# The fourth tile's ramp and two gates change places with the second tile's split in a Strassen-style two-layer MLP kernel

## The edit

In ScalarE's program the ramp of C21 comes before the high part of C12 in every group. In VectorE's program the gates of C21 and C22 come before the low part of C12, which then stands ahead of the low part of C21. The first and the last group keep their order on ScalarE.

```diff
@@ ScalarE, in every group G @@
                 make_ramp(C22, G)
                 if 0 < G < LAST:
                     split_gated(C11, G)
-                    split_gated(C12, G)
                 make_ramp(C21, G)
-                if G == 0:
+                if G < LAST:
                     split_gated(C12, G)
             split_gated(C21, LAST)
             split_gated(C12, LAST)
@@ VectorE, in every group G @@
                 if G > 0:
                     gate(C21, G - 1)
-                    if G == 1:
-                        split_gated(C12, 0)
                     gate(C22, G - 1)
+                    split_gated(C12, G - 1)
                     split_gated(C21, G - 1)
                 aside(G, 0)
                 seed_u4(G)
...
                 if 0 < G < LAST:
                     split_gated(C11, G)
-                    split_gated(C12, G)
             split_gated(C11, LAST)
             gate(C21, LAST)
```

## The computation

```python
qn = q / (norm(q, axis=1) + 1e-6)        # q, k, v: (1, 6016, 256)
kn = k / (norm(k, axis=1) + 1e-6)
a = softmax(kn.T @ qn / tau)             # 256 x 256
x = v @ a                                # 6016 x 256
h = x @ w_in                             # 256 -> 2048
x = (h * clip(h + 3, 0, 6) / 6) @ w_out  # 2048 -> 256
h = maximum(x @ w_in2, 0)
out = (h * h) @ w_out2
```

## Where the time went without the edit

| | |
|---|---|
| time, median of 3 runs | 1038.56 us (1038.0 to 1039.75) |
| profiled execution, its own time | 1037.87 us |
| profiled execution, its span | 1036.1 us |
| TensorE matmul busy | 1026.4 us, 99% |
| VectorE busy | 784.3 us, 76% |
| ScalarE busy | 668.6 us, 65% |
| GpSimd busy | 148.9 us, 14% |
| chain that ended last | TensorE 96%, VectorE 2%, ScalarE 1% |
| granted TensorE clock, mean | 0.999 of full speed |

### Profiler output for the unedited kernel

How to read it: one execution, slowest core, us unless ns; L and a number is a source line. 1 busy time by engine, 2 the same in 40 slices (tenths; PEclk the granted TensorE clock), 3 DMA queues, 4 the chain that set the end, 5 groups by cost and what they waited for, 6 DMA issues and landing times.

```text
span 1036.1 us, 13634 instructions
## 1 busy us (share of the span) xinstructions
PE 1026.4 (99%) x4640; PEld 862.8 (83%) x4640; DVE 784.3 (76%) x1203; ACT 668.6 (65%) x1125; POOL 148.9 (14%) x173
## 2 busy tenths in 40 slices
PE   9999999999999999999999999999999999999997
PEld 8978788888888888888998878888888888888997
DVE  6888977877877877777877787777787787787765
ACT  7877666666766666666667666665665665565654
POOL 4579400000000000100166720000000000000000
PEclk9999999999999999999999999999999999999999
DMA  9821101000101101111012201011003003100101
GB/s 338 265 78 41 42 21 45 17 11 31 41 1 41 36 1 41 31 41 41 1 41 83 87 1 42 1 43 40 1 1 81 1 1 77 41 1 1 41 1 36
DMA packets 71718, 46.24 MB, mean 45 GB/s; under 512 B 51424, under 2 KB 60896, under 8 KB 71648
## 3 DMA queue, kind: packets, MB, share of 16 engines
q1 hardware_dynamic: 69792, 44.91, 14.6%
q10 hardware_dynamic: 1856, 0.46, 0.2%
HBM read 33.03 MB, written 12.32 MB: 44 GB/s over the span
## 4 chain that ended last, share of the span: by engine, by line
PE 96%; DVE 2%; ACT 1%; issue 1%; DMA 0%; POOL 0%; SPq 0%; DVEq 0%; ACTq 0%; POOLq 0%
PE acc L589 16%; PE acc L593 16%; PE acc L590 16%; PE bank_bc L566 8%; PE bank_bc L568 8%; PE bank_bc L567 8%; PE bank_a L567 4%; PE bank_a L568 4%; PE bank_a L566 4%; PE acc L521 4%; PE bank_e L568 2%; PE bank_e L566 2%; PE bank_e L567 2%; DVE gated_lo L1040 1%; DVE xr L899 0%
## 5 line engine op out<-in xcount | busy, mean ns | idle before, releaser
L1040 DVE TENSOR_TENSOR gated_lo<-gated,gated_hi 128x512 fp32r<-128x512 f32 (+1 forms) x384 | 270.5, 706 | 115.3 <-ACT gated_hi L798 114.8
L593 PE MATMUL acc<-gated_lo,wo_hi 128*128 128x512 f32 (+1 forms) x768 | 295.9, 385 | 0.6 <-DVE gated_lo L1040 0.6
L589 PE MATMUL acc<-gated_hi,wo_lo 128*128 128x512 f32 (+1 forms) x768 | 296.0, 385 | 0.0
L590 PE MATMUL acc<-gated_hi,wo_hi 128*128 128x512 f32 (+1 forms) x768 | 295.8, 385 | 0.0
L798 ACT ACTIVATE gated_hi<-gated 128x512 fp32r<-128x512 f32 (+1 forms) x384 | 236.1, 616 | 31.0 <-PE acc L593 26.9
L593 PEld LDWEIGHTS acc<-gated_lo,wo_hi 128*128 128x128 f32 x768 | 144.2, 188 | 28.4 <-DVE gated_lo L1040 1.4
L589 PEld LDWEIGHTS acc<-gated_hi,wo_lo 128*128 128x128 f32 x768 | 144.2, 188 | 27.3 <-ACT gated_hi L798 0.2
L590 PEld LDWEIGHTS acc<-gated_hi,wo_hi 128*128 128x128 f32 x768 | 144.2, 188 | 26.7
L566 PE MATMUL bank_bc<-xs_hi,wi_hi 128*128 128x512 f32 (+1 forms) x384 | 149.4, 389 | 1.8 <-DVE bank_bc L1052 1.2
L567 PE MATMUL bank_bc<-xs_lo,wi_hi 128*128 128x512 f32 (+1 forms) x384 | 148.0, 385 | 0.0
L568 PE MATMUL bank_bc<-xs_hi,wi_lo 128*128 128x512 f32 (+1 forms) x384 | 148.0, 385 | 0.0
(11 more groups left out here) (129 smaller groups left out, 1346.6 us busy)
## 6 DMA issues: line engine op xcount, KB each, us to landing
qk<-q_dram SPq DMA_DIRECT2D x23, 256.0 KB, 7.5
qk<-k_dram SPq DMA_DIRECT2D x23, 256.0 KB, 8.1
v_raw<-v_dram SPq DMA_DIRECT2D x40, 128.0 KB, 3.1
y_dram<-y_sb SPq DMA_DIRECT2D x10, 512.0 KB, 2.6
xr<-y_dram SPq DMA_DIRECT2D x10, 512.0 KB, 4.9
out_dram<-out_sb SPq DMA_DIRECT2D x40, 128.0 KB, 2.8
w_in_raw<-w_in_dram SPq DMA_DIRECT2D x4, 512.0 KB, 5.8
w_out_raw<-w_out_dram SPq DMA_DIRECT2D x1, 2048.0 KB, 8.2
```

What stands on the lines that cost most here:

```text
L589: nc.tensor.matmul(to, wo_lo[:, f, cols], gated_hi[:, tile, 0:n], start=(upper and g == 0), stop=False)
L590: nc.tensor.matmul(to, wo_hi[:, f, cols], gated_hi[:, tile, 0:n], start=False, stop=False)
L593: mm = nc.tensor.matmul(to, wo_hi[:, f, cols], gated_lo[:, tile, 0:n], start=False, stop=(not upper and g == GROUPS - 1))
L1040: nc.vector.tensor_tensor(gated_lo[:, tile, 0:n], gated[:, tile, 0:n], gated_hi[:, tile, 0:n].bitcast(F32), ALU.subtract) \
```

## Forecast, written ahead of the run

The prediction took TensorE to bound the kernel, with ordinary groups unchanged and 0.4 us won in crowded groups: 1038.56 - 0.4, about 1038.2 us, range 1036.8 to 1039.3.

## Measured

About level: a run takes 0.2% less time than it did.

The changed kernel took 1036.13 us (median of 15 runs, 1034.85 to 1039.22) against 1038.28 us (15 runs) for the kernel before: a ratio of 0.998, 95% interval 0.9974 to 0.9987. It is 2.15 us faster.

The account below looks back on a forecast made before the run.

Parts of the forecast that it names:

- TensorE bounds the kernel: Where the change acts, TensorE was taken as the limit: busy all 100.00 us in the stretch 700 to 800 us.
- an ordinary group keeps its time: In ordinary groups the earlier seed gains only slack and the later low part of C12 is still in time: no change.
- the gate of C21 can start about 0.7 us earlier: On VectorE in an ordinary group, the gate moves from 707.24 to some 706.6; ScalarE's seed of bank_b gains about 0.06 us.
- the low part of C12 has 6 us to spare: On VectorE, it slips 1.4 us and ends near 708.7, while TensorE asks for it at 715.00.
- the one on the crowded groups: Where VectorE is nearly full, work ahead of the next seed stays the same; only short waits for C12's high part fill.
- The size: Of TensorE's 1.2 us of waits plus 0.7 us idle in 590 to 600, 0.4 us was counted as won.
- The strongest way to slower: ScalarE's high part of C12 puts the seed 0.25 us past its slack in some ten crowded groups: 1041 us.

## Review

### Why the prediction was wrong

The time was predicted as 1038.2 us, practically unchanged, and the change brought 2.15 us. The main cause of the gain: in crowded groups VectorE reaches the next seed of `bank_c` sooner, because the low part of C12 now stands in a wait of VectorE that was bare. That wait is for ScalarE's high part of C21. In group 4, VectorE idled 0.64 us there before and 0.26 after, and the seed came at 3.61 us into the group in place of 4.46. TensorE, which is due at that seed at 4.76 and at a second result of VectorE, `h`, nine matmuls later, lost 0.53 us at the one and 0.44 at the other before, and practically nothing after. Three groups of 96 (4, 5 and 53) carry 2.43 of the 3.0 us between the two profiles. In these three groups VectorE's operations were also shorter in the changed kernel, and how much of the gain that is stays open (below).

The clearest test changes nothing but two neighbours. With the low part of C12 put behind that of C21 at the four places ahead of groups 3, 4, 5 and 53, the wait is bare again, 1.41 us in group 4 and 1.49 in group 53, and the kernel takes 1039.17 us, no less than the 1038.13 of the kernel before beside it, where the change as it stands took 1036.13 against 1038.28. In group 53 it lost 1.47 us against 0.34, though VectorE's operations ahead of the seed were shorter, 5.28 against 5.65 us.

Point by point:

- That TensorE bounds the kernel and that an ordinary group keeps its time was right: 10.20 us before and after.
- That the gate of C21 can start about 0.7 us earlier and this gains nothing, as ScalarE's seed of `bank_b` waits for a product anyway, was right for the ordinary group: the seed starts 0.94 us into it before and 0.88 after. It does not hold in group 4, where the seed had waited for the late gate and went from 1.29 to 0.88 us into the group, and the high part of C21 behind it came 0.4 us sooner. By itself the early gate is worth nothing, as the kernel of 1039.17 us has it too.
- That the low part of C12 has 6 us to spare was right: in the changed kernel's ordinary group it ends 1.15 us into the group, and TensorE takes it up at 7.93.
- The step that failed is the one on the crowded groups: "the work ahead of the next seed is the same in sum; only VectorE's short waits for the high part of C12 (0.22 us in the ordinary group) can be filled". The operations are the same in number, but the wait worth filling is another one, that for the high part of C21. It cannot be over before 2.03 us into a group, since the high part stands behind the seed of `bank_b` on ScalarE. With both gates done by about 0.6 us there is room for a whole operation. The prediction moved the low part into this gap and did not count the gap, though the ordinary group of the kernel before has it as well, with 0.64 us.
- The size was bounded from wrong rows. The prediction took 1.2 us of TensorE's waits and 0.7 us of its idle time, and 0.4 of them as won, a share for which it gives no reason. The 0.7 us is one of the three waits in the 1.2, the one at 598.89 us, and so was counted twice. The bound was still too low, as the gaps between starts of matmuls in the kernel before add up to more: groups 3, 4, 5 and 53 were 0.35, 1.02, 0.63 and 1.31 us over 10.20, 3.3 us together. A matmul is shown with 0.39 us and the next starts 0.227 us behind it, so a gap counts as idle only beyond 0.16 us. The count of matmuls showed it: from 590 to 600 us there were 42 where an undisturbed stretch has 45 or 46, and from 100 to 110 also 42. By the spacing about 1.0 us was lost in each of the two, where the busy time says 0.70 and 0.43. For TensorE the Trainium skill says this in "Perfetto Trace Analysis", section "Identifying Performance Opportunities": matmul busy time is no good measure there, as matmuls are pipelined. The trace agrees.
- The strongest way to slower, ScalarE's seed held up by the high part of C12, did not occur in the changed kernel. With ScalarE's order alone the kernel was slower (1040.17 us); where its groups got longer by waits, VectorE's queue was waiting for the later high part.

Both halves of the change are needed. VectorE's new order alone took 1039.73 us and ScalarE's alone 1040.17, and neither had any of the gain against the 1038.13 of the kernel before beside them. Of the 1.6 and 2.0 us by which they were slower, groups 1 to 95 show 0.35 and 0.95; the rest stays open. In the old order C12's low part filled VectorE's wait for the ramp of C21 (0.69 us bare when it was moved away alone). Only with the ramp moved ahead too is that wait gone and the low part free to fill the later one.

Why only three groups: VectorE must have no time to spare, and it has least where GpSimd works: from 100 to 110 and from 590 to 600 us GpSimd was busy 9.84 of 10 us, and VectorE 9.36 and 9.76. With extra GpSimd work in groups 8 to 39 VectorE's low parts went from 692 to 835 ns, and 12 further groups of the kernel before lost 0.30 to 0.41 us each, 4.3 us in all, against none in the changed kernel under the same load (1044.47 against 1036.57 us). In the first of them VectorE's idle time ahead of the seed was 0.82 us in the one kernel and 0.43 in the other, while its operations differed by 0.11. This makes the effect appear where there was none, and there it is mostly the filled wait.

What is not settled: the share of the filled wait in the three groups. From the low part of C11 to the seed, VectorE's idle time shrank by 0.42 us in group 4 and its operations by 0.42. In group 5 it was 0.17 and 1.0, with a start 0.48 us later. In group 53 it was 0.2 and 0.8, nearly all of it in the five operations with both inputs in SBUF (4.98 against 5.76 us). In group 3 it went the other way: the idle time fell from 0.64 us to nothing, the operations grew from 5.35 to 6.13, and the group lost 0.45 us in place of 0.35. So a filled wait pays only where the operations do not get longer with it. The new order at the four places ahead of groups 3, 4, 5 and 53 alone, with 1036.95 us in all, had the same sequence in group 53 and kept 0.93 us of loss where the full change has 0.34. Another 0.81 us of what it lacks lies in groups 43 to 47, where its matmuls were spaced 0.207 us apart in place of 0.203 and no order had been changed. Whether the new order as such makes VectorE's operations shorter, or how they happen to fall against GpSimd's, wasn't told apart.

### What to carry to other kernels

When an operation is moved in an engine's queue, write down the engine's idle time at the place that it leaves and at the place that it goes to; the one pays by what it uncovers and the other by what it covers, and here both engines had to change for the first to vanish. Look for the effect in the few stretches where that engine is nearly full, not in the ordinary period. For TensorE, measure lost time by spacing or number of matmuls in a window, not by busy time or by the listed waits.

### What the runs showed of the hardware

VectorE's operations with two inputs in SBUF are lengthened by GpSimd's work, from 0.68 us to between 0.8 and 1.5 in groups 4 and 53, and from 692 to 835 ns on average under the extra load. Operations that read one input from PSUM (0.65 to 0.70 us) or one input from SBUF (the transpose, 0.70 us) kept their time in the same groups. In groups 3 to 5 and 53 of all these kernels the gate of C22, whose two inputs lie both in SBUF, took 0.68 to 1.25 us and the gate of C21, which reads PSUM, never more than 0.69. This is the rule of the Trainium skill, "SBUF — State Buffer", section "Who interferes with whom": a VectorE instruction with two SBUF inputs contends with a GpSimd instruction that reads SBUF. The trace agrees on which operations are hit. It gives them 0.1 to 0.8 us more, beside GpSimd operations of 0.4 to 1.5 us. Not each one beside a GpSimd operation is lengthened: in groups 12 to 39 of the loaded kernel before, the gate of C22 took 0.68 us every time, with GpSimd at work beside it.
